# Attention stage of an attention and mixture-of-experts kernel: chunk 0's product placed before chunk 1's scores, decay tables and half of the keys' decay on ScalarE, router products dealt anew

**Profiler page.** One profiled execution on the slowest core, in us unless ns is written; L12 is line 12 of the kernel. 1 busy time (PEld: TensorE's weight loads), 2 busy tenths in 40 slices (PEclk: granted clock), 3 DMA queues, 4 the chain that ended last, 5 costly groups with the idle time before them and its releaser, 6 DMA issues.

```text
span 1032.2 us, 17048 instructions
## 1 busy us (share of the span) xinstructions
PE 1005.1 (97%) x6145; PEld 902.7 (87%) x6145; DVE 732.0 (71%) x2509; ACT 517.2 (50%) x1052; POOL 159.2 (15%) x146
## 2 busy tenths in 40 slices
PE   8999888899999999999999999999999999999997
PEld 7999744788889889988998889988998999989996
DVE  2899978877788778877887788778877643454321
ACT  1466645435463546354635463546354635453543
POOL 3799901000010002000200010001000110011001
PEclk9999989999999999999999999999999999999999
DMA  9888624510142014201330133013301340033000
GB/s 343 316 284 279 229 83 143 194 42 1 68 148 71 1 62 139 87 1 62 124 103 1 62 119 106 1 62 98 129 1 62 100 161 26 1 112 113 1 1 31
DMA packets 30276, 102.31 MB, mean 99 GB/s; under 512 B 3952, under 2 KB 4080, under 8 KB 30064
## 3 DMA queue, kind: packets, MB, share of 16 engines
q1 hardware_dynamic: 26352, 88.63, 25.8%
q0 software_dynamic: 3840, 12.59, 3.8%
HBM read 88.62 MB, written 12.58 MB: 98 GB/s over the span
## 4 chain that ended last, share of the span: by engine, by line
PE 83%; POOL 8%; DVE 4%; DMA 2%; issue 2%; ACT 1%; SPq 0%; POOLq 0%; DVEq 0%
PE psum L731 26%; PE psum L733 25%; PE psum L732 25%; POOL product L1299 4%; POOL kdec L1289 1%; POOL qdec L1285 1%; PE psum L593 1%; PE psum L662 1%; DMA rows_io<-x_rows,tok 1%; PE psum L724 1%; PE psum L579 1%; DVE hits L1019 1%; DMA chunk<-qkv 1%; PE psum L651 1%; PE psum L705 0%
## 5 line engine op out<-in xcount | busy, mean ns | idle before, releaser
L1231 DVE SCALAR_TENSOR_TENSOR soft<-psum,soft 128x384 f32<-128x384 f32 x128 | 71.1, 556 | 129.4 <-ACT soft L912 128.8
L731 PE MATMUL psum<-mT_hi,kept 128*128 128x384 f32 x416 | 145.5, 350 | 0.0
L733 PE MATMUL psum<-mT_hi,kept 128*128 128x384 f32 x416 | 140.1, 337 | 0.0
L732 PE MATMUL psum<-mT_lo,kept 128*128 128x384 f32 x416 | 139.9, 336 | 0.0
L908 ACT ACTIVATE soft<-psum 128x384 f32<-128x384 f32 x128 | 63.0, 492 | 133.1 <-PE psum L733 133.1
L733 PE MATMUL psum<-kept,a_lo 128*128 128x512 f32 x312 | 123.6, 396 | 0.0
L732 PE MATMUL psum<-kept,a_hi 128*128 128x512 f32 x312 | 123.1, 395 | 0.0
L731 PE MATMUL psum<-kept,a_hi 128*128 128x512 f32 x312 | 122.0, 391 | 0.0
L1312 POOL DMA_INDIRECT rows_io<-x_rows,tok x24 | 25.2, 1050 | 577.0 <-DVE tok L1197 572.1
L918 ACT CAST a_hi<-soft 128x384 fp32r<-128x384 f32 x128 | 65.7, 513 | 92.7 <-DVE soft L1231 92.7
L731 PE MATMUL psum<-xT_hi,wa_hi 128*128 128x384 f32 x256 | 89.8, 351 | 0.4 <-DVE xT_lo L1204 0.4
(11 more groups left out here) (159 smaller groups left out, 2270.8 us busy)
## 6 DMA issues: line engine op xcount, KB each, us to landing
w_raw<-w_expert SPq DMA_DIRECT2D x64, 512.0 KB, 3.6
chunk<-qkv SPq DMA_DIRECT2D x48, 512.0 KB, 6.0
w_raw<-w_mlp SPq DMA_DIRECT2D x37, 512.0 KB, 3.5
x_rows<-row SPq DMA_DIRECT2D x24, 256.0 KB, 2.9
gate_cols<-gate_c SPq DMA_DIRECT2D x1, 2048.0 KB, 10.7
qtab<-c_qtab SPq DMA_DIRECT2D x5, 256.0 KB, 7.0
mask<-c_mask SPq DMA_DIRECT2D x1, 512.0 KB, 5.2
rows_io<-x_rows,tok POOLq DMA_INDIRECT x24, 3.5
```

What stands on the lines that cost most here:

```text
L731: e.matmul(o, lh, rh, start=start, stop=False, skip_group_check=True)
L732: e.matmul(o, lh, rl, start=False, stop=False, skip_group_check=True)
L733: return e.matmul(o, ll, rh, start=False, stop=stop, skip_group_check=True)
L1231: e.scalar_tensor_tensor(out=q, in0=psum[:, work_bank(("step", s)), 0:CAP], scalar=0.0, in1=q, op0=ALU.max, op1=ALU.add).then_inc(soft_don ...
```

**Old kernel.**

| what | value |
|---|---|
| time, median of 3 runs | 1033.71 us (1031.06 to 1035.8) |
| the profiled execution's own time | 1034.13 us |
| its span in the trace | 1032.2 us |
| start of the router's first step (end of the logits) | 131.64 us after the span's start |
| VectorE, GpSimd, TensorE, ScalarE busy from 60 to 75 us | 15.00, 15.00, 15.00, 9.31 us of 15.00 |
| chain of waits, 0 to 260 us, share of the GpSimd products | 17.5% |
| load of gate_cols (2048 KB): issued, time to landing | 14.3 us, 10.7 us |
| DMA rate from 15 to 30 us | 395 GB/s |

**Task.**

```python
# attention: B, H, S, Dh = 4, 8, 768, 64
for t in range(S):
    state = gamma * state + k[t] (outer) v[t]        # per batch and head
    y[t]  = scale * q[t] @ state
x = y as 3072 rows of 512
# router: greedy by logits = x @ w_gate, each expert takes at most 3072 / 8 rows
out[mask_e] = relu(x[mask_e] @ w1[e]) @ w2[e]
# second MLP
h = out @ w_in;  g = relu(h) + log1p(exp(-abs(h)));  return g @ w_out
```

**Change tried.** On TensorE chunk 0's product with v is put ahead of chunk 1's scores, the state part of chunk 0 behind them, and the filler products of the start are dealt as 36 before the first scores and 40 after, in place of 30, 20 and 20. Only chunks 0 and 23 keep their router product on TensorE; chunk 1's goes to VectorE and GpSimd. GpSimd takes 3, 2, 3, 2, 3, 2 of a batch's experts in place of 3, 2, 2, 2, 2, 3. ScalarE decays four of the eight heads' keys, one instruction a head, and makes the query tables of chunks 2 to 5 from that of chunk 1, so four table loads fall away. The loads of the start are reordered: the mask comes in two halves, and gate_cols is issued before the fourth chunk's loads in place of after them. ScalarE's sums of chunk 22 move behind the copy of the transposed row of chunk 23.

```diff
-        GATE_ON_PE = (0, 1, NT - 1)
+        GATE_ON_PE = (0, NT - 1)
+        KEY_ACT = 4
...
         def pool_experts(n):
-            return 3 if n % NCH in (0, NCH - 1) else 2
+            return 3 if n % NCH in (0, 2, 4) else 2
...
             load_qk(0)
-            e.dma_start(mask[:], ...).then_inc(ld_mask, 16)
-            e.dma_start(small[:], c_small).then_inc(ld_const, 16)
+            for half in range(2):
+                e.dma_start(mask[:, half], ...).then_inc(ld_mask[half], 16)
             load_kv(0)
-            e.dma_start(ktab[:], ...).then_inc(ld_const, 16)
-            e.dma_start(gate_rows[:], gate).then_inc(ld_const, 16)
+            e.dma_start(ktab[:], ...).then_inc(ld_ktab, 16)
             load_qk(1)
-            w.wait_ge(ld_mask, 16)
-            load_qtab(1)
+            e.dma_start(small[:], c_small).then_inc(ld_const, 16)
+            w.wait_ge(ld_mask[1], 16)
+            e.dma_start(qtab[:, 1], ...).then_inc(ld_qtab, 16)
             load_kv(1)
             w.wait_ge(ld_kv[0], 16)
             load_qk(2)
-            load_qtab(2)
+            e.dma_start(gate_rows[:], gate).then_inc(ld_rows, 16)
             w.wait_ge(ld_qk[1], 16)
             load_kv(2)
             w.wait_ge(ld_kv[1], 16)
+            e.dma_start(gate_cols[:]..., gate_c.partition_broadcast(P)).then_inc(ld_gate, 16)
...
                     load_kv(n + RING - 1)
-                    if n + RING - 1 < NCH:
-                        load_qtab(n + RING - 1)
...
-                if n == 0:
-                    e.dma_start(gate_cols[:]..., gate_c.partition_broadcast(P)).then_inc(ld_gate, 16)
...
-            keep_busy(30, Y_BANKS[2])
+            keep_busy(36, Y_BANKS[2])
             for n in range(NT + 3):
-                if n < NT:
-                    scores(n)
-                    if n < 2:
-                        keep_busy(20, Y_BANKS[2])
-                if 1 <= n <= NT:
-                    outputs(n - 1)
+                if n == 1:
+                    keep_busy(40, Y_BANKS[2])
+                    y_product(0)
+                    scores(1)
+                    with_state(0)
+                else:
+                    if n < NT:
+                        scores(n)
+                    if 1 <= n <= NT:
+                        y_product(n - 1)
+                        with_state(n - 1)
...
+            def next_table(c):                           # ScalarE
+                ...
+                for a in range(NPAIR):
+                    e.activation(qtab[:, c, a, :], qtab[:, c - 1, a, :], ACT.Copy,
+                                 scale=per_chunk[:, a:a + 1]).then_inc(qtab_made, 1)
+            def decay_keys(n):                           # ScalarE
+                ...
+                for h in range(KEY_ACT, H):
+                    e.activation(kdec[:, n % 2, h, :], k[:, h, :], ACT.Copy,
+                                 scale=ktab[:, c, h:h + 1]).then_inc(keys_by_act, 1)
             for n in range(NT + 3):
                 if 1 <= n <= NT:
                     keep_rows(n - 1)
+                if n < NT and n % NCH < NCH - 1:
+                    decay_keys(n)
+                if 1 <= n <= NCH - 2:
+                    next_table(n + 1)
...
                     if m == NT - 1:
-                        w.wait_ge(ld_const, 48)
+                        keep_dots(m - 1)
...
-                elif 2 <= n < NT + 2:
-                    ...                                  # the sums of chunk m
+                elif 0 <= m < NT - 2:
+                    keep_dots(m)                         # the sums of chunk m
...
-                        e.tensor_tensor(kdec[:, n % 2], k..., ktab[:, c, :]...to_broadcast([P, H, Dh]), ALU.mult)
+                        e.tensor_tensor(kdec[:, n % 2, 0:KEY_ACT], k...[:, 0:KEY_ACT],
+                                        ktab[:, c, 0:KEY_ACT]...to_broadcast([P, KEY_ACT, Dh]), ALU.mult)
```

More of the change, by code:

```diff
@@ L47, in tables @@
     n_tile = B * n_chunk
+    per_chunk = np.repeat(gamma ** P, Dh).reshape(n_pair, 2 * Dh).T
     small = {
+        "per_chunk": per_chunk,
         "ident": np.eye(P),
@@ L169, in build @@
         assert X_RING == RING - 1
-        GATE_ON_PE = (0, 1, NT - 1)
-        ld_mask = sem("ld_mask")
+        GATE_ON_PE = (0, NT - 1)
+        KEY_ACT = 4
+        ld_mask = [sem(f"ld_mask{i}") for i in range(2)]
+        ld_ktab = sem("ld_ktab")
         ld_const = sem("ld_const")
+        ld_rows = sem("ld_rows")
         ld_gate = sem("ld_gate")
-        ld_qtab = [sem(f"ld_qtab{c}") for c in range(NCH)]
+        ld_qtab = sem("ld_qtab")
         ld_qk = [sem(f"ld_qk{i}") for i in range(RING)]
@@ L187, in build @@
         state_clear = sem("state_clear")
+        qtab_made = sem("qtab_made")
         decayed = sem("decayed")
+        keys_by_act = sem("keys_by_act")
         scored = sem("scored")
@@ L249, in build @@
         ident = small[:, at["ident"][0]:at["ident"][1]]
+        per_chunk = small[:, at["per_chunk"][0]:at["per_chunk"][1]]
         prefer = small[:, at["prefer"][0]:at["prefer"][1]]
@@ L498, in load_kv @@
                 e.dma_start(chunk[:, n % RING, CH // 2:CH], qkv[n, :, CH // 2:CH]).then_inc(ld_kv[n % RING], 16)
-            def load_qtab(c):
-                e.dma_start(qtab[:, c], c_qtab.rearrange("p (c a b) -> p c a b", c=NCH, a=NPAIR)[:, c]).then_inc(ld_qtab[c], 16)
             load_qk(0)
-            e.dma_start(mask[:], c_mask.rearrange("p (a b) -> p a b", a=2)).then_inc(ld_mask, 16)
-            e.dma_start(small[:], c_small).then_inc(ld_const, 16)
-            load_kv(0)
-            e.dma_start(ktab[:], c_ktab.rearrange("p (a b) -> p a b", a=NCH)).then_inc(ld_const, 16)
-            e.dma_start(gate_rows[:], gate).then_inc(ld_const, 16)
-            load_qk(1)
-            w.wait_ge(ld_mask, 16)
-            load_qtab(1)
+            for half in range(2):
+                e.dma_start(mask[:, half], c_mask.rearrange("p (a b) -> p a b", a=2)[:, half]).then_inc(ld_mask[half], 16)
+            load_kv(0)
+            e.dma_start(ktab[:], c_ktab.rearrange("p (a b) -> p a b", a=NCH)).then_inc(ld_ktab, 16)
+            load_qk(1)
+            e.dma_start(small[:], c_small).then_inc(ld_const, 16)
+            w.wait_ge(ld_mask[1], 16)
+            e.dma_start(qtab[:, 1], c_qtab.rearrange("p (c a b) -> p c a b", c=NCH, a=NPAIR)[:, 1]).then_inc(ld_qtab, 16)
             load_kv(1)
@@ L519, in sync_program @@
             w.wait_ge(ld_kv[1], 16)
+            e.dma_start(gate_cols[:].rearrange("p e d -> p (e d)"), gate_c.partition_broadcast(P)).then_inc(ld_gate, 16)
             def load_raw(n, src):
@@ L530, in sync_program @@
                     load_kv(n + RING - 1)
-                    if n + RING - 1 < NCH:
-                        load_qtab(n + RING - 1)
                 elif n < NT:
                     load_raw(n - (NT - RING + 1), w_mlp[FM - 1 - (n - (NT - RING + 1))])
-                if n == 0:
-                    e.dma_start(gate_cols[:].rearrange("p e d -> p (e d)"), gate_c.partition_broadcast(P)).then_inc(ld_gate, 16)
             for n in range(RING - 1, KEPT):
@@ L581, in scores, with y_product @@
                 mm.then_inc(scored, 1)
-            def outputs(n):
+            def y_product(n):
                 c = n % NCH
@@ L595, in outputs, with with_state @@
                                   start=h == 0, stop=c == 0 and h == H - 1, skip_group_check=True)
+                if c == 0:
+                    mm.then_inc(y_ready, 1)
+            def with_state(n):
+                c = n % NCH
+                _, _, _, v = attention_parts(n)
+                y_bank = Y_BANKS[n % 3]
                 if c > 0:
@@ L601, in outputs @@
                                       start=False, stop=a == NPAIR - 1, skip_group_check=True)
-                mm.then_inc(y_ready, 1)
+                    mm.then_inc(y_ready, 1)
                 if c < NCH - 1:
                     w.wait_ge(decayed, decays_upto(n))
+                    w.wait_ge(keys_by_act, (H - KEY_ACT) * states_upto(n))
                     if n > 0:
@@ L615, in gate_turn @@
                 w.wait_ge(row_out, n + 1)
-                w.wait_ge(ld_const, 48)
+                w.wait_ge(ld_const, 16)
                 for k in range(KD):
@@ L623, in gate_product @@
                 w.wait_ge(rowT_kept, gates_upto(n))
+                w.wait_ge(ld_rows, 16)
                 for k in range(KD):
@@ L847, in keep_low, with keep_dots @@
                 e.copy(kept_half(m)[2], psum[:, kept_bank(m), :]).then_inc(kept_split, 1)
-            dots = 0
+            def next_table(c):
+                if c == 2:
+                    w.wait_ge(ld_qtab, 16)
+                    w.wait_ge(ld_const, 16)
+                else:
+                    w.wait_ge(qtab_made, NPAIR * (c - 2))
+                for a in range(NPAIR):
+                    e.activation(qtab[:, c, a, :], qtab[:, c - 1, a, :], ACT.Copy,
+                                 scale=per_chunk[:, a:a + 1]).then_inc(qtab_made, 1)
```

(41 more changed lines are left out.)

**Outcome.** Slower: a run takes 0.69% more time than it did.

The changed kernel took 1040.64 us (median of 4 runs, 1040.0 to 1043.58) against 1032.66 us before in the same runs. The ratio is 1.0069, with a 95% interval of 1.0041 to 1.0098. Measured again on another occasion it was 1.0067 (1.0041 to 1.0093). The profiled execution took 1043.58 us, with a span of 1041.8 us against 1032.2 us.

The account below looks back on a forecast made before the run. TensorE, VectorE and GpSimd were taken as all busy nearly throughout the first 132 us, so relieving one gives only what the next leaves. 1.5 us in the body and 2 us in the tail gave 1030.3 us, range 1026.5 to 1034.

Parts of the forecast that it names:

- The step that failed: At the start, gate_cols ahead of chunk 3's loads makes them land later: chunk 3's scores at about 22.5 us, not 21.73.
- The body: First stage up to TensorE's last product: less work on GpSimd, VectorE and TensorE, late chunk 3 included, gives 1.5 us.
- The tail: End of the stage, row 23 and its transposed copy: with ScalarE's sums behind the copy, about 2 us go.
- The way to the other side that the prediction named: ScalarE's decays delay state copies 0.3 us in 20 chunks; with late chunk 3, 1037 us; slower by over 0.5%: 0.07.

**Why the prediction was wrong.**

It said 1030.3 us, about 3.5 us faster; measured were 1040.64 us, 8 us slower by the medians and 7 us by the ratio of 1.0069.

The main cause is the place of the gate_cols load. The change issues its 2 MB ahead of the loads of the fourth chunk, which is chunk 3 (the chunks count from 0). In the changed kernel's trace TensorE therefore stood idle for 3.96 us before that chunk's scores, and its granted clock fell to 0.50, 1.2 GHz. That one move of a load, made alone in the kernel before, raised the time from 1032.95 to 1039.48 us (ratio 1.0050, 1.0028 to 1.0072). Taken back together with the second cause, below, it brought the changed kernel to 1031.99 us, a ratio of 0.9990 (0.9966 to 1.0014) to the kernel before.

**The step that failed** is the sentence that chunk 3's scores would start at about 22.5 us in place of 21.73 because gate_cols goes ahead of their load, taken as a slip of under a microsecond. Two things in it were off. First, it set the landing of the load against the old start of the scores, while the same change lets TensorE arrive earlier: it had finished chunk 2's step at about 19.6 us, and the load landed at 23.47 us (so the scores, at 23.52 us, came only 1.0 us later than forecast). Second, and larger, it priced the wait as its length alone. From chunk 3's scores to chunk 4's the changed kernel took 10.35 us (23.52 to 33.87). With filler products on TensorE during the waits (matmuls of ones, no part of the result), and the loads as late, the same step took 5.65 us (23.60 to 29.25). So the fall of the clock cost 4.70 us on top of the 3.96 us of idleness. The kernel before shows the same with that load alone moved: from chunk 3's scores to chunk 4's it took 11.59 us (23.19 to 34.78) in place of 6.15 us (21.73 to 27.88).

The Trainium skill's page "TensorE: Matmul & The Clock Gate", in "What's actually happening", says that "the default state is throttled, and activity releases the throttle". The trace agrees: 0.50 from 25 to 30 us after the idle stretch, 1.00 with that stretch filled.

**A second cause that the prediction didn't have.** ScalarE's copy of chunk 0's router logits stands behind the four key decays (1.06 us) and the new table (1.27 us) of its step, and the bank that it frees is the one into which chunk 3's product goes. TensorE waited 1.42 us there, the clock fell again, and from that product to chunk 5's scores it took 6.70 us in place of the 3.74 us of the kernel with fillers. Moving this copy alone ahead of the decays and the table took the changed kernel to 1034.96 us (ratio 1.0040, 1.0014 to 1.0066); taking back the load order alone gave 1035.68 us (1.0029, 1.0007 to 1.0051). Neither is enough by itself: with gate_cols late again, TensorE ran into a wait of 2.16 us for the next chunk's load, which had got behind gate_cols, and the clock fell there. With the copy moved too, that wait was 0.69 us in the one profile, but the two kernels are alike up to that point, so the copy did not shorten it. What the copy is worth once the load order is back rests on the times, 1035.68 against 1031.99 us, and the intervals of their two ratios just overlap.

**How much was the clock.** With fillers in the three waits, the loads and ScalarE's order left as they were, the ratio to the kernel before went from 1.0067 (1.0041 to 1.0093) to 1.0017 (0.9993 to 1.0042). By these ratios about 5 of the 7 us are the clock and the rest is the waiting itself. But the medians of the same set, 1038.88 and 1036.59 us, are only 2.3 us apart, and two profiles of the changed kernel differ as much: at chunk 5's scores one was 7.14 us behind the kernel with fillers (43.15 against 36.01 us), the other 3.27 us (39.28 us). That the clock is a large part is shown; its size is between 2 and 7 us, and differs from one execution to the next. The kernel before loses time to its clock as well: its five runs of that set with a mean granted clock of 0.993 or more took 1030.60 to 1031.55 us, below its median of 1034.37 us. The five such runs of the kernel with fillers took 1035.27 to 1036.67 us, so at a like clock the waits and what else the change does cost about 4 us.

**The body: 1.5 us were expected, and nothing came from the lighter GpSimd.** Its key decay did fall from 1.05 to 0.62 us a chunk. But from chunk 5's scores to the end of chunk 23's product the kernel took 91.17 us before and 90.91 us after, and 90.92 us with both causes removed. GpSimd was hardly lighter there: with both causes removed its decays fell from 15.8 to 9.1 us in this stretch, its products rose from 56.6 to 62.4 us, and in all it was busy for 88.36 us against 88.43 us. Nor did the other engines leave room: TensorE, with a granted clock of 1.00, was busy for 74.15 us of the 75 us from 45 to 120 us before and for 74.45 us after, VectorE for 75.00 and 74.75 us. GpSimd's instructions made up 77% of the chain of waits in this stretch before, 36% after and 19% with both causes removed, while the length of the stretch stayed the same: three engines were close to one another, and GpSimd alone did not set the pace. The 2.38 us that the version with both causes removed is ahead at chunk 5 come from the start.

**The tail: 2 us off were expected, and it became 1.2 us longer** (6.94 to 8.14 us from the last product to the logits; 0.7 us longer in four of the six profiles of the changed kernel and its variants). The forecast counted two waits for ScalarE's sums, that of row 23 (1.7 us) and that of its transposed copy; the change touches only the latter. The transposed row was no longer held up, as foretold, and was copied 3.44 us after the last product in place of 4.14. The wait of row 23 itself stayed (its copy came 1.66 us after the last product, before the change 1.68), since the sums ahead of it are those of chunk 21, which the change doesn't move. And chunk 22 now has three products on GpSimd with two buffers for them, the third waited for ScalarE's deferred sum, and the copy of the last logits comes behind that product's sum and two weight copies in ScalarE's order. TensorE had the last logits ready at about 140.0 us; they were copied at 141.94 us. This is read from the order of the rows; no run moved these copies.

**The way to the other side that the prediction named**, ScalarE's decays delaying the state copies by 0.3 us in each of 20 chunks, did not happen: the decays take 1.06 us a chunk, yet the stretch from chunk 5 to chunk 23 is not longer. In the body ScalarE's added work cost nothing that these traces show; it hurt at the start, in front of the logits copy.

**What to carry to other kernels.**

A wait on TensorE can cost more than its length, since the work behind it may run at half rate; here 3.96 us of wait cost 8.66 us in the trace of the slowest run. Not every wait was followed by a fall of the clock, so such a wait is given two prices. When a large load is moved ahead of smaller ones, set its landing against the time at which the consumer will arrive after the change, and follow the displaced loads one by one, since the next one in line can be hit in their stead. When a copy that frees a buffer stands in an engine's program behind added work, ask who waits for that buffer, even where that engine has time to spare.

**What the runs showed of the hardware.**

The length of a wait did not by itself say whether the clock falls. It fell after waits of 1.37, 1.42, 1.85, 1.89, 2.16, 2.28 (chunk 1's scores in the kernel before), 2.77 and 3.96 us, and it stayed at 1.00 after one of 1.95 us (the kernel with both causes removed) and one of 1.16 us (the changed kernel's first profile). Two profiles of the same changed kernel had their first fall at different chunks, at 23.5 us and at 15 us.

A single core's time spreads with the clock: in one set, 28 runs of the kernel before reach from 1030.29 to 1040.99 us. The mean granted clock, which is on record for every run, was 0.992 to 0.994 in the nine fastest of them (up to 1031.49 us) and 0.985 in the slowest. That falls of the clock behind such waits make the spread is likely but was not shown, as only a profile tells where the clock fell.

A load behind a large one landed late: in the changed kernel chunk 3's first half, 512 KB, issued 0.37 us after gate_cols, landed 11.40 us after its issue, against 5.4 us for the same load when gate_cols alone was put behind it and a median of 5.9 us for all 48 such loads. The Trainium skill's page "DMA: Bandwidth & Descriptors", in "Queues, rings and completion order", says that each DMA engine takes descriptors in ring order; the trace agrees with these numbers.
